# High and low halves of a split matrix product: in turn, or four and four

### Which function is being tuned?

```python
e_idx = np.argmax(logits, axis=1)
for e in range(E):
    mask = e_idx == e
    if not mask.any():
        continue
    h = np.maximum(x[mask] @ w1[e], 0.0)      # 192 -> F = 1024
    ye = h @ w2[e]                            # 1024 -> D = 192
    out[mask] = gate_w[mask, None] * eom[mask, e, None] * ye
```

### What was edited?

In each step the four matmuls of `h_hi` are issued first, behind a wait for `h_hi` alone, then a wait for `h_lo` and the four matmuls of `h_lo`. The operations, their operands and their number are the same, and so are the waits for the banks at a block's first step and the signals `rows_ps` after the low matmuls.

```diff
             def rows(b, par, fc, n):
                 i = (n * NBLK + b) * FC + fc
-                pe.wait_ge(lo_sb, i + 1)
+                pe.wait_ge(hi_sb, i + 1)
                 for s in range(B):
                     if fc == 0 and s < B - 1:
                         wait_for(pe, y_sb, (n * NBLK + b - 1) * B + s + 1)
                     elif fc == 0:
                         wait_for(pe, yhi_sb, n * NBLK + b)
                     nc.tensor.matmul(p_y[s][:, 0:2 * D], h_hi[:, fc % 4, s * P:(s + 1) * P], w2s[:, fc, :],
                                      start=(fc == 0), stop=False)
+                pe.wait_ge(lo_sb, i + 1)
+                for s in range(B):
                     mm = nc.tensor.matmul(p_y[s][:, D:2 * D], h_lo[:, fc % 4, s * P:(s + 1) * P], w2s[:, fc, 0:D],
                                           start=False, stop=(fc == FC - 1))
                     if fc == FC - 1 or s == B - 1:
                         mm.then_inc(rows_ps, 1)
```

### What did one profiled run look like?

One profiled execution on the slowest core, in us unless ns is written; L12 is line 12 of the kernel. 1 busy time (PEld: TensorE's weight loads), 2 busy tenths in 40 slices (PEclk: granted clock), 3 DMA queues, 4 the chain that ended last, 5 costly groups with the idle time before them and its releaser, 6 DMA issues.

```text
span 588.9 us, 13228 instructions
## 1 busy us (share of the span) xinstructions
PE 559.6 (95%) x4338; PEld 516.4 (88%) x4338; DVE 441.9 (75%) x927; ACT 290.9 (49%) x674; POOL 124.1 (21%) x91
## 2 busy tenths in 40 slices
PE   1999999999999978899999999999999999999995
PEld 1888999999988834589999999999999999999995
DVE  6778888888877866267777777777777777777775
ACT  2134334433343444256556655665566556655662
POOL 5545444445555023220000000000000000000000
PEclk9999999999999998999999999999999999999999
DMA  6558544445540180301100100001000100010011
GB/s 238 166 170 241 184 165 164 162 162 171 195 152 11 26 190 2 107 1 43 41 27 27 41 39 27 27 39 41 27 27 36 44 27 27 35 45 27 27 39 45
DMA packets 20520, 48.04 MB, mean 82 GB/s; under 512 B 2063, under 2 KB 13071, under 8 KB 18830
## 3 DMA queue, kind: packets, MB, share of 16 engines
q1 hardware_dynamic: 20494, 47.71, 24.6%
HBM read 36.69 MB, written 11.01 MB: 81 GB/s over the span
## 4 chain that ended last, share of the span: by engine, by line
PE 88%; DVE 5%; ACT 2%; issue 2%; DMA 1%; POOL 0%; SPq 0%; ACTq 0%; DVEq 0%; POOLq 0%
PE bank L880 29%; PE bank L663 21%; PE bank L882 13%; PE bank L869 9%; PE bank L698 4%; PE bank L688 3%; PE bank L842 2%; PE bank L860 2%; PE bank L705 2%; ACT xcT L481 1%; PE bank L726 1%; DMA w2e<-in_moe_w 1%; PE bank L813 1%; DVE rsm L1042 1%; PE bank L714 1%
## 5 line engine op out<-in xcount | busy, mean ns | idle before, releaser
L880 PE MATMUL bank<-w2s,h_hi 128*128 128x384 f32 x896 | 266.1, 353 | 0.0
L882 PE MATMUL bank<-w2s,h_lo 128*128 128x192 f32 x896 | 224.3, 250 | 0.0
L1240 DVE SCALAR_TENSOR_TENSOR h_lo<-bank,h_hi 128x512 fp32r<-128x512 f32 x224 | 154.8, 692 | 50.0 <-ACT h_hi L612 45.6
L612 ACT ACTIVATE h_hi<-bank 128x512 fp32r<-128x512 f32 x224 | 135.4, 605 | 98.0 <-PE bank L869 94.9
L882 PEld LDWEIGHTS bank<-w2s,h_lo 128*128 128x128 f32 x896 | 170.4, 190 | 9.3
L880 PEld LDWEIGHTS bank<-w2s,h_hi 128*128 128x128 f32 x896 | 169.0, 189 | 0.1
L663 PE MATMUL bank<-ident,prod 128*128 128x128 f32 x1176 | 135.6, 273 | 0.0
L663 PEld LDWEIGHTS bank<-ident,prod 128*128 128x128 f32 x1176 | 129.0, 140 | 5.1 <-issue 5.0
L982 DVE TENSOR_TENSOR prod<-x_raw,bank 128x1536 f32<-128x1536 f32 x70 | 121.9, 1744 | 0.3 <-DVE x_raw L1114 0.2
L399 POOL TENSOR_TENSOR prod<-x_raw,w_pool 128x1536 f32<-128x1536 f32 x28 | 79.2, 2829 | 93.5 <-DVE w_pool L963 73.9
L869 PE MATMUL bank<-cT,gs 128*128 128x512 f32 x224 | 94.6, 423 | 0.1
(11 more groups left out here) (131 smaller groups left out, 449.2 us busy)
## 6 DMA issues: line engine op xcount, KB each, us to landing
x_raw<-in_x SPq DMA_DIRECT2D x13, 1344.0 KB, 5.7
out<-y_all SPq DMA_DIRECT2D x28, 384.0 KB, 2.4
sw<-in_moe_w SPq DMA_DIRECT2D x8, 768.0 KB, 7.5
w_raw<-in_weight_gen SPq DMA_DIRECT2D x14, 224.0 KB, 7.3
sw1a<-in_moe_w SPq DMA_DIRECT2D x4, 768.0 KB, 11.2
sw1b<-in_moe_w SPq DMA_DIRECT2D x1, 3072.0 KB, 17.2
x_raw<-in_x SPq DMA_DIRECT2D x1, 768.0 KB, 5.8
w1e<-in_moe_w SPq DMA_DIRECT2D x2, 384.0 KB, 4.8
```

The lines of the kernel that those rows point to most:

```text
L612: nc.scalar.activation(h_hi[:, fc % 4, :], p_h[fc % 2][:, :], ACT.Relu).then_inc(hi_sb, 1)
L880: nc.tensor.matmul(p_y[s][:, 0:2 * D], h_hi[:, fc % 4, s * P:(s + 1) * P], w2s[:, fc, :], start=(fc == 0), stop=False)
L882: mm = nc.tensor.matmul(p_y[s][:, D:2 * D], h_lo[:, fc % 4, s * P:(s + 1) * P], w2s[:, fc, 0:D], start=False, stop=(fc == FC - 1))
L1240: nc.vector.scalar_tensor_tensor(h_lo[:, fc % 4, :], p_h[fc % 2][:, :], 0.0, h_hi[:, fc % 4, :].bitcast(F32), ALU.max, ALU.subtract).then_ ...
```

### How long did it take before?

| | |
|---|---|
| time, median of 3 (lowest to highest) | 591.18 us (590.82 to 593.4) |
| profiled execution, its own time | 590.69 us |
| its span | 588.9 us |
| granted TensorE clock, mean | 0.995 |
| TensorE matmul / weight load, busy | 559.6 us (95%) / 516.4 us (88%) |
| VectorE busy | 441.9 us (75%) |
| ScalarE busy | 290.9 us (49%) |
| GpSimd busy | 124.1 us (21%) |
| L880, high matmul, 128x384, x896 | 353 ns each |
| L882, low matmul, 128x192, x896 | 250 ns each |
| L869, hidden matmul, 128x512, x224 | 423 ns each |
| L1240, h_lo on VectorE, x224 | 692 ns each |
| L612, h_hi on ScalarE, x224 | 605 ns each |

### Did it help?

The kernel now needs 3.4% more time.

The changed kernel takes 611.3 us, median of 4 runs (609.92 to 613.67), against 591.0 us for the kernel before beside it: ratio 1.0342, 95% interval 1.0305 to 1.038, or 20.3 us more. It is slower, as forecast, but by more than the range allowed. The profiled execution took 613.67 us, its span is 611.8 us, and the mean granted TensorE clock was 0.991; the other three runs had 0.995, as the profiled one of before, so the clock doesn't explain the difference. Of the 22.9 us between the two spans, 2.3 us lie ahead of the last stage (its first hidden matmul starts at 252.66 us and started at 250.38 before); the rest lies in the stage.

The account below looks back on a forecast made before the run. The prediction took TensorE to bound the last stage, with nearly no change inside a step; 13.5 us at 27 borders and 0.5 us at the end gave 605 us, lowered to 602 for a small gain within steps, range 590 to 607.

Parts of the forecast that it names:

- TensorE bounds the stage and can't take up a wait: Last stage: TensorE's one wait is 0.7 us, at the very end, so it has no slack to absorb a wait.
- the release is late by 0.51 us: Block's last step: first low matmul moves from 416.43 to about 416.94, and the end of y_hi from 418.96 to 419.47.
- release and demand add up against the time in hand: Block border: y_hi ends later, the next block's fourth high matmul comes earlier (419.32 to 418.99); 0.36 us were between them.
- the size of a border, 0.5 us: Each of 27 block borders: fourth high matmul, due at 418.99, waits until about 419.5; 13.5 us in all.
- the sum: Block borders: late y_hi against early fourth high matmul gives 0.5 us a border, 27 x 0.5 = 13.5 us.
- nearly no change inside a step: Within a step: same eight weight loads and matmuls, and the two waits cost nothing, so nearly no change.
- 3 us taken off: Steps of the last stage: 602 us taken in place of 605, for a small gain within the steps.
- the sum of 605 us: Whole kernel: 13.5 us at the 27 borders and 0.5 us at the end give 605 us.
- 0.5 us at the end: End of the kernel: the late release adds 0.5 us once more, after the 27 borders.
- The strongest way to a faster kernel: High-low pairs writing one bank: 0.03 us less a pair saves 27 us, near 578 us; chance of over 0.5% faster 0.16.

### Why was the prediction right on the mechanism and wrong on the size?

**The main cause.** The changed kernel is 20.3 us slower (611.3 against 591.0 us), and about 16.5 us of it arise at the 27 borders between blocks: TensorE waits there until the banks of the finished block have been read, last of all for ScalarE's `y_hi`. The new order finishes the first bank of a block's last step some 0.5 us later and asks for the fourth bank of the next block 0.33 us earlier; only 0.36 us were in hand. With the new order in just the first and last step of each block the kernel took 607.67 us (ratio 1.0294), with it in just the six inner steps 593.01 us (1.0037). With TensorE's order kept as changed and only ScalarE's and VectorE's work at the border reordered, so that `y_hi` came 0.5 us earlier and VectorE's rows no earlier, it took 602.43 us, 8.9 us less. Most of the border loss that stayed is, by the trace, the wait for VectorE's third row.

**Right: TensorE bounds the stage and can't take up a wait.** A block grew from 11.80 to 12.55 us, and 27 x 0.75 us is the whole difference.

**Right: the release is late by 0.51 us and the chain behind it moves by as much.** The prediction had `y_hi` end 3.21 us after the last step's first high matmul; measured, 419.15 - 415.92 = 3.23 us.

**Right in the main: release and demand add up against the time in hand.** With the last step alone put back in turn the kernel took 596.9 us, with the first step alone 601.74 us. But by this sum the late release alone would cost 0.51 - 0.36 = 0.15 us a border and the early demand alone nothing; the traces have 0.29 and 0.09 us. Most of the difference is the term that was missing, the next point.

**Wrong: the size of a border, 0.5 us.** The late start itself measured 0.53 us, as reckoned. But the sum counted to the start of the waiting matmul, and what waits is its weight load, which usually starts some 0.17 us ahead of it. Held back, the load runs in the open: the low matmul behind the late high one started after 0.28 us and not 0.17. That restart, 0.11 us, had no term in the sum. A border costs about 0.61 us, or 16.5 us in all, where the sum had 13.5.

**Not in the prediction: VectorE's rows.** The prediction had the fourth high matmul wait for `y_hi` and let the second and third come on time. In the trace the third already starts 0.19 us late, behind VectorE's third row. That the sum holds with this left out is luck: `y_hi` comes last and covers it. It matters as soon as `y_hi` is made earlier, when 8.9 us came back and not the whole.

**Wrong: nearly no change inside a step, and then 3 us taken off.** The forecast went from the sum of 605 us down to 602 "for a small gain within the steps", which no row supported. The steps became slower: 1.384 us against 1.367 in the traces, some 4 us in all; with the new order in the six inner steps alone 2.2 us were measured. That the extra wait is the reason was ruled out: with a single wait ahead of all eight matmuls the kernel took 611.55 us. What makes four and four some 0.017 us slower a step stays open. The distances of the weight loads, averaged over the plain steps, say only where it lies: those beside the four low matmuls add up to 0.443 us against 0.433, those beside the four high ones to 0.707 against 0.701. A kernel that issued each low matmul one place later, high 0, high 1, low 0, high 2, low 1, high 3, low 2, low 3, was 4 us slower than before too, and all but about 1 us of that lies in its steps; so two matmuls of a kind in a row may be enough, but this was only argued.

**Wrong: 0.5 us at the end.** From the last step's first high matmul to the store of the last rows it takes 3.44 us in both traces (584.04 - 580.60 and 606.95 - 603.51). In the last block VectorE does a sum over all tokens (`same`) first, and it ends later than the `y_lo` that the first row needs, before and after.

The terms together: 602, with the deduction of 3 put back, 3 us for the restart, about 4 for the steps and half a microsecond less at the end, make 611.5 against the measured 611.3, outside a range that ended at 607.

**Right: the weight load sets the cost of a low matmul, not the bank.** The strongest way to a faster kernel was that a pair costs 0.29 us because both matmuls write one bank in a row. With low matmuls one place later, never in the bank of their neighbour, the kernel took 594.93 us and not 563. With 96 of the 192 columns left out it took 591.39 us in place of 591.0. With 256 and 320 columns it took 598.23 and 623.71 us: a low matmul costs a floor of about 108 ns, the distance of the weight load beside it from the next load in the traces, or its columns, whichever is more. The kernel before already ran at this floor, so the reordering had nothing to win there. The Trainium skill, in "TensorE: Matmul & The Clock Gate", section "LDWEIGHTS (loading the stationary operand)", puts a weight load at its columns divided by 1.2, in ns; for 128 columns that is an estimate of 107 ns. The traces agree with 108 ns.

No version here beats the kernel before. With its TensorE order kept and `y_hi` made earlier, that kernel took 591.66 us (ratio 1.0009, 0.9994 to 1.0024), since the kernel before never waits at a border.

### What carries over to other kernels?

When the order of matmuls over several PSUM banks is changed, write down for each bank when its last write comes and when its first overwrite is due, and compare the shift of both with the time in hand; here 0.51 us of release and 0.33 us of demand met 0.36 us. What waits is the matmul's weight load, so add one open load, here 0.11 us, to every new wait, and also where the matmul itself would be just on time. Look at every bank and every engine that reads one, not only at the last: behind `y_hi` stood VectorE's row, and making `y_hi` alone earlier gave back about half of the borders' loss. Grouping matmuls by kind saved nothing here, where every one loads its own weights, and it finished all the group's banks late; with the old order back in the first and last steps, 18 of the 20 us were gone.

### What did the runs show of the hardware that was not expected?

A wait for a bank held back the weight load of the waiting matmul and not only the matmul: load and matmul started together at 419.20, the next load 0.11 us later, and the distance to the next matmul was 0.28 us in place of 0.17. Even with the matmul on time (the last step alone in turn) the held load cost 0.1 us. The floor of a 128x128 load shows as a bend in the time against the columns, flat from 96 to 192, up by 8.5 ns a matmul at 256 and by 28 ns more at 320; in the traces the load beside a low matmul is 108, 108, 117 and 146 ns ahead of the next load, while the record of one load lasts 190 ns. Two orders of the same instructions without waits between them differed by 0.01 to 0.02 us a step (ratio 1.0037 for 168 steps); the traces show in which distances, but not why.
